# Attention and two-layer networks on one core: turns one step earlier, y copies on one engine, products regrouped

**Profiler page.** The page is one execution under the profiler, slowest core; times in us unless marked ns, Lnnn a source line. Parts: engine busy times, 40 slices in busy tenths (PEclk is TensorE's granted clock), DMA queues, the critical chain, the costliest instruction groups (busy, mean ns, idle before and its releaser), DMA issues.

```text
span 924.8 us, 14283 instructions
## 1 busy us (share of the span) xinstructions
PE 902.9 (98%) x5754; PEld 758.0 (82%) x5754; DVE 449.8 (49%) x614; ACT 301.1 (33%) x561; POOL 293.0 (32%) x267
## 2 busy tenths in 40 slices
PE   8989989999999999999999999999999999999998
PEld 7979878887887888788888888888888888888886
DVE  7885755555555555565335553333333333333332
ACT  4533322323322322332245442232332332332322
POOL 4322222222222222222234334234243343343322
PEclk9999999999999999999999999999999999999999
DMA  9421212111111111110213200010100100100101
GB/s 303 135 78 40 78 40 62 45 39 49 39 40 39 39 40 57 44 45 1 69 34 103 69 1 1 2 33 1 35 1 1 34 1 1 35 1 0 35 1 34
DMA packets 31984, 39.44 MB, mean 43 GB/s; under 512 B 2096, under 2 KB 25136, under 8 KB 31920
## 3 DMA queue, kind: packets, MB, share of 16 engines
q1 hardware_dynamic: 31920, 38.55, 13.6%
HBM read 33.82 MB, written 4.72 MB: 42 GB/s over the span
## 4 chain that ended last, share of the span: by engine, by line
PE 88%; DVE 5%; issue 1%; ACT 1%; DVEq 0%
PE y_ps L737 13%; PE y_ps L738 13%; PE y_ps L736 13%; PE h_ps L736 10%; PE h_ps L738 9%; PE h_ps L737 9%; PE a_ps L737 3%; PE a_ps L736 3%; PE a_ps L738 3%; PE a_ps L672 3%; PE a_ps L694 2%; DVE prod L518 2%; PE a_ps L689 2%; PE t_ps L737 1%; PE t_ps L736 1%; PE t_ps L738 1%
## 5 line engine op out<-in xcount | busy, mean ns | idle before, releaser
L355 POOL TENSOR_TENSOR g_lo<-g,g_hi 128x512 fp32r<-128x512 f32 (+1 forms) x208 | 255.7, 1229 | 587.2 <-ACT g_hi L443 587.1
L736 PE MATMUL y_ps<-g_lo,w_hi 128*128 128x512 f32 (+1 forms) x624 | 233.6, 374 | 0.8 <-POOL g_lo L355 0.6
L738 PE MATMUL y_ps<-g_hi,w_lo 128*128 128x512 f32 (+1 forms) x624 | 233.1, 373 | 0.0
L737 PE MATMUL y_ps<-g_hi,w_hi 128*128 128x512 f32 (+1 forms) x624 | 233.0, 373 | 0.0
L436 ACT ACTIVATE g<-h_ps 128x512 f32<-128x512 f32 (+1 forms) x151 | 83.5, 553 | 338.4 <-PE h_ps L738 333.5
L736 PE MATMUL h_ps<-x_lo,w_hi 128*128 128x512 f32 (+1 forms) x453 | 174.2, 385 | 11.7 <-DVE x_lo L570 10.1
L583 DVE SCALAR_TENSOR_TENSOR g<-g 128x512 f32<-128x512 f32 x96 | 66.4, 692 | 227.6 <-ACT g L436 227.6
L738 PE MATMUL h_ps<-x_hi,w_lo 128*128 128x512 f32 (+1 forms) x453 | 167.3, 369 | 0.0
L737 PE MATMUL h_ps<-x_hi,w_hi 128*128 128x512 f32 (+1 forms) x453 | 166.9, 368 | 0.0
L736 PEld LDWEIGHTS y_ps<-g_lo,w_hi 128*128 128x128 f32 x624 | 117.9, 189 | 22.7 <-issue 1.0
L737 PEld LDWEIGHTS y_ps<-g_hi,w_hi 128*128 128x128 f32 x624 | 117.9, 189 | 20.8
(11 more groups left out here) (85 smaller groups left out, 829.8 us busy)
## 6 DMA issues: line engine op xcount, KB each, us to landing
qk_sb<-qk SPq DMA_DIRECT2D x24, 448.0 KB, 3.9
y_all<-w SPq DMA_DIRECT2D x16, 384.0 KB, 8.2
alpha_sb<-decays SPq DMA_DIRECT2D x24, 224.0 KB, 3.1
v_sb<-v SPq DMA_DIRECT2D x24, 192.0 KB, 4.1
y<-y_all SPq DMA_DIRECT2D x18, 256.0 KB, 2.5
qk_sb<-w SPq DMA_DIRECT2D x8, 384.0 KB, 3.1
alpha_sb<-w SPq DMA_DIRECT2D x4, 384.0 KB, 3.2
att<-w SPq DMA_DIRECT2D x4, 384.0 KB, 2.9
```

The source lines that it names most:

```text
L355: nc.gpsimd.tensor_tensor(g_lo[:, s % G_RING, 0:w_], g32[:, s % G32_RING, 0:w_], g_hi[:, s % G_RING, 0:w_].bitcast(F32), ALU.subtract).the ...
L736: nc.tensor.matmul(out_, wh, lo, start=start, stop=False)
L737: nc.tensor.matmul(out_, wh, hi, start=False, stop=False)
L738: last = nc.tensor.matmul(out_, wl, hi, start=False, stop=stop)
```

**Timings so far.**

| what | value |
|---|---|
| median of 3 runs | 927.0 us (924.56 to 927.31) |
| the profiled execution's own time | 927.29 us |
| its span | 924.8 us |
| PE busy | 902.9 us (98%) |
| DVE busy | 449.8 us (49%) |
| ACT busy | 301.1 us (33%) |
| POOL busy | 293.0 us (32%) |
| PE waits of k transposes (L662) for `x_lo` | 2.3 us, 4 times |
| ScalarE activation 128x512 (L436) | 553 ns each |
| VectorE scan `prod` 112x516 (L518) | 2042 ns each |
| chain that ended last | 88% PE, 5% DVE, 1% ACT |
| granted TensorE clock | 0.995 of full speed |

**Computes.**

```python
for t in range(S):
    state = alpha[:, :, t, :, None] * state + np.einsum('bhd,bhe->bhde', k[:, :, t], v[:, :, t])
    y[:, :, t] = np.einsum('bhd,bhde->bhe', q[:, :, t], state)
x = y.transpose(0, 2, 1, 3).reshape(B * S, H * D)
h = x @ w_in                                            # first network
x = (np.maximum(h, 0.0) + alpha1 * np.minimum(h, 0.0)) @ w_out
h = x @ w_in2                                           # second network
g = np.where(h >= 1, h, np.where(h <= -1, 0.0, (h + 1) ** 2 / 4.0))
out = g @ w_out2
```

**Patch.** The turns of a block's units go from steps 1, 5, 9, 13 to steps 0, 4, 8, 12, and the unit's other stages move with them. Inside the step loop ScalarE makes all three copies of y (VectorE made the middle one before); behind the last block VectorE still makes the middle one. In the outputs of a unit, all state products now come ahead of all products with `att`, those of e = 0 ahead of those of e = 1, and the state products wait for one of the two masked halves only.

```diff
-        _u, _turn = STARTS[_n] + _j, FT * (_n - 1) + 13 - 4 * (SIZES[_n] - 1 - _j)
+        _u, _turn = STARTS[_n] + _j, FT * (_n - 1) + 12 - 4 * (SIZES[_n] - 1 - _j)
         for _stage, _lag in (("decay", 5), ("scores", 2), ("mix", 1), ("turn", 0)):
...
                     if f == 0 and n >= 1:
-                        copy_y(n - 1, 0)
-                        copy_y(n - 1, 2)
+                        for m in range(KT):
+                            copy_y(n - 1, m)
...
-                    if f == 0 and n >= 1:
-                        copy_y(n - 1, 1)
...
+                pe.wait_ge(masked, 2 * u + 1)
+                halves = [slice(HALF * i, HALF * (i + 1)) for i in range(2)]
+                if not fresh(u):
+                    pe.wait_ge(state_done, 2 * states_before(u - 1))
+                    for h in range(PAIRS):
+                        for t in halves:
+                            nc.tensor.matmul(o[t, 2 * HD * h:2 * HD * (h + 1)], q[:, h, t], state[0:ROWS, u % 2, h],
+                                             start=h == 0, stop=False, skip_group_check=True)
                 for e in range(2):
                     pe.wait_ge(masked, 2 * u + e + 1)
-                if not fresh(u):
-                    pe.wait_ge(state_done, 2 * states_before(u - 1))
-
-                halves = [slice(HALF * i, HALF * (i + 1)) for i in range(2)]
-                for h in range(PAIRS):
-                    if not fresh(u):
-                        for t in halves:
-                            nc.tensor.matmul(o[t, 2 * HD * h:2 * HD * (h + 1)], q[:, h, t], state[0:ROWS, u % 2, h],
-                                             start=True, stop=False)
-                    for e in range(2):
+                    for h in range(PAIRS):
                         c = slice((2 * h + e) * HD, (2 * h + e + 1) * HD)
                         for t in halves:
-                            last = nc.tensor.matmul(o[t, c], att_of(u)[:, e, h, t], vs[:, c], start=fresh(u),
-                                                    stop=fresh(u) or e == 1)
+                            last = nc.tensor.matmul(o[t, c], att_of(u)[:, e, h, t], vs[:, c], start=fresh(u), stop=True,
+                                                    skip_group_check=True)
                 last.then_inc(outputs_done, 1)
```

**Outcome.** The kernel now needs 1.5% less time.

The changed kernel took 912.39 us, median of 4 runs (911.93 to 912.85), beside 927.15 us for the kernel before (924.56 to 927.32, 4 runs): ratio 0.9847, 95% interval 0.9829 to 0.9865. That is 1.5% faster. The profiled span fell from 924.8 to 910.2 us, by 14.6 us; the forecast was 917.2 us with a range down to 913.5 us.

A forecast was written before the change was run, and what follows sets the result against it. The prediction took TensorE to bound the kernel, busy for 902.9 of 924.8 us. It summed 927.0 - 10.1 (waits for x_lo) + 1 (left standing) - 0.5 (grouping) to about 917.2 us, range 913.5 to 922.5.

The forecast's parts named there:

- Sum: 927.0 - 10.1 + 1 - 0.5: Whole kernel: time before, less five block-end waits for x_lo, plus waiting left standing, less grouping; about 917.2 us.
- 1 us left standing: Sum's allowance for waits for x_lo that remain if VectorE is the limit in the short second block; up to 2 us.
- Now has some 4.4 us more: Block ends: x_lo, late by 1.5 to 2.7 us, gains about 4.4 us, so every such wait should go.
- the reservation: Short second block: VectorE may be the limit there, leaving up to 2 us of the waits for x_lo.
- The third y copy moved to ScalarE ... off the path: 0: Once per block: the copy costs ScalarE about 0.6 us, but ScalarE is a third busy, so 0 on the end.
- the way to end slower: Block starts: ScalarE's three 0.55 us copies hold TensorE 12 times, 20 us less 10 regained: 937 us; slower, chance 0.03.
- Grouping gives 0 to 1 us over 20 units: Unit outputs: alternating state and att products costs at most about 0.03 us per switch, so grouping gains 0 to 1 us.

**Why the prediction was partly right, and where its sum fell short.**

**The main cause.** The kernel is bound by TensorE. At five block ends TensorE stood idle for `x_lo`, which VectorE made only after a whole decay; the change puts one step more between the last turn and the next block's first product, which removes all five waits (10.1 us) and, with them, two stretches in which TensorE ran at half its clock (3.15 us). With the turns back at steps 1, 5, 9, 13 and all else of the change kept, the waits of 10.1 us returned and the kernel took 925.06 us; with the shift and the y copies alone it took 914.26 us, 13.3 us less than the kernel before beside it. The forecast had the direction and this mechanism right.

**"Sum: 927.0 - 10.1 + 1 - 0.5": the term that was missing.** The sum was the time before, less the five waits as printed, plus 1 us left standing, less 0.5 us for the grouping. It took each wait at the idle time that the profile prints and put at nothing what comes with a pause. That was the step that failed. (As written it gives 917.4 us, not the 917.2 us stated; the 0.2 us don't matter here.) By the traces, blocks 2 to 4 became shorter by 1.84 to 1.89 us each for a printed wait of 1.54 us: around such a pause the first product starts 1.93 us behind the last one ahead of it, where without a pause it is 0.23 us, and the next one 0.34 us behind instead of 0.23 us. So a pause costs about 0.3 us more than printed. And behind the two waits of 2.73 us the granted clock was 0.50 for some 3 us. When TensorE was given idle products in place of most of those two pauses, with `x_lo` as late as ever, the clock stayed at 1.00 and blocks 0 and 1 were shorter by 1.56 and 1.59 us. Together this is over 4 us of the miss of 4.8 us; the rest of the account is in the paragraphs below. Both were in the trace of the kernel before: products every 0.43 us behind 127.95 us instead of every 0.23 us, and a mean clock of 0.995.

**"Now has some 4.4 us more ... unless VectorE is the limit in the short second block, where I leave up to 2 us standing".** The 4.4 us are a step of 512 tokens. The two waits of 2.73 us stand in blocks of 256 tokens, where the 18 products of a step start 0.12 us apart and take some 2.2 us, less than `x_lo` was late. So the reservation was right in kind: VectorE is still a little late there. But no first product waits, because the scores of the next unit now stand in front of it, and their k transposes take what is left of the wait (3.0 us instead of 2.3 us over the kernel). Of the 10.1 us of waits, 3.15 us of clock and about 1.3 us around the pauses, 12.9 us arrived (the shortening of blocks 0 to 5 between the kernel before and the one with the shift and the copies), so about 1.7 us were given back. By the starts in the trace of the kernel after, nearly all of it was lost in one step of block 0 and one of block 1, the last ahead of the next block's first product: the k transposes start 0.59 and 0.65 us behind the product ahead of them instead of 0.12 us, and the second product of that step 0.42 and 0.33 us behind instead of 0.12 us, 1.5 us together.

**"The third y copy moved to ScalarE ... off the path: 0".** The cost on ScalarE is indeed nil: the three copies of block 2 take 1.63 us and end at 211.57 us, and TensorE needs the banks at 213.17 us. But the forecast treated the move as an unrelated extra, and it is what makes the shift possible. The shift puts a decay of 6.2 us into the last step of a block, and a copy that stands behind it on VectorE is 3.0 to 3.5 us late. With the shift alone the kernel took 937.9 us, slower than before by 1.2%, with 15.9 us of new waits for that copy and a stretch at half clock at four of the five. The forecast named 937 us as the way to end slower, with ScalarE's copies holding TensorE at the start of every block. That it is near 937.9 us is chance: the copy that was late there is VectorE's, and in the changed kernel TensorE waits for no copy.

**"Grouping gives 0 to 1 us over 20 units".** The forecast took this from a possible cost of alternating between state products and products with `att`. There is none: 1.63 us for a unit's outputs either way. The size, though, came out inside the forecast's range, and that was luck. Its gain is another one that the forecast didn't name: the state products no longer wait for the second masked half, which removes one wait of 0.8 us in block 0. Block 0 is 0.84 to 0.86 us shorter with it, whether the shift is there or not.

**What stays open.** When a pause brings a stretch at half clock isn't settled: its length alone does not decide it (see the last section). 0.68 us of the 14.6 us lie ahead of the first step. Kernels whose instructions are the same up to there differ by up to 0.52 us (23.64 to 24.16 us), so this can't be laid to the change. That VectorE's decay is what made `x_lo` late was shown by putting the decay behind it: every wait of a first product vanished. But that kernel took 948.74 us, because the scores and the k transposes in front of them then waited, 30.6 us in 23 places, 24.7 us of them laid to the decay's products by the profile. The account of the 14.6 us of span is 10.1 + 3.15 + 1.3 - 1.7 + 1.0 (the grouping, blocks 0 to 5) + 0.7 (ahead of the first step); the 1.3 us are an estimate from the 0.3 us beside each pause, and 3.15 us is the price in one execution.

**What to carry to other kernels.**

- Price a pause of the bounding engine at the distance between the starts of the instructions around it, and look at the granted clock behind it. Here the printed 10.1 us of waits stood for about 14.5 us.
- When a stage is moved to another step, go through the queue of every engine at the new place: what now stands behind its longest piece, and who waits for that? A decay of 6.2 us one step earlier made a copy of 0.68 us cost 23.6 us, waits and half clock together.
- A late result behind a long operation can be cured by letting its reader come later or by turning the two around. Each has to be checked against the readers of the long operation, and here the second cost 23 us.

**What the runs showed of the hardware that I had not expected.**

- A pause of 2.73 us was enough, at both places, for TensorE to be granted half its clock for about 3 us afterwards, worth 1.6 us; pauses of 1.54 us at three places were not followed by it. With the pauses broken by idle products, the remaining 0.95 us did nothing.
- 1.54 us is not a safe length for all that. With the decay one step later, two of four pauses of 1.48 us had a stretch at 0.50 behind them, and so had four of six pauses of 2.00 us.
- Pauses of equal length need not cost the same. With the shift alone there were three of 3.02 us: behind the one that ended at 316.32 us the clock was 0.50 from 317 to 320 us, behind the one at 405.34 us it was 1.00 up to 408 us. Nor does one kernel get the same clock each time: 21 executions of the kernel before had means of 0.994 to 0.998.
- Products of 112x96 and 128x48 that alternate on TensorE take as long as the same products in two groups, 1.63 us for the 24 products of a unit (48 instructions in the trace).
